# The first gated group's first layer made directly, and a finer spread of x combinations

**Profiler page.** One profiled execution on the slowest core, in us unless ns is written; L12 is line 12 of the kernel. 1 busy time (PEld: TensorE's weight loads), 2 busy tenths in 40 slices (PEclk: granted clock), 3 DMA queues, 4 the chain that ended last, 5 costly groups with the idle time before them and its releaser, 6 DMA issues.

```text
span 1350.7 us, 33125 instructions
## 1 busy us (share of the span) xinstructions
PE 1306.0 (97%) x12146; PEld 1057.2 (78%) x12146; DVE 945.2 (70%) x1842; ACT 612.8 (45%) x1335; POOL 1015.1 (75%) x1356
## 2 busy tenths in 40 slices
PE   8899999999999999999999989999999997699999
PEld 6687887887888878887877768888888886488887
DVE  6967778777777777777756566767676766666665
ACT  5644334433455534445555444343434343455542
POOL 7976766777777777777646888787878786788872
PEclk8999999999999999999999989999999999899999
DMA  5343333333334343433223220111101010010101
GB/s 163 97 147 109 121 120 120 119 122 113 116 101 132 114 151 103 130 104 101 90 83 117 71 71 31 64 36 35 61 35 62 32 41 31 0 48 24 48 1 71
DMA packets 61070, 112.57 MB, mean 83 GB/s; under 512 B 7152, under 2 KB 31984, under 8 KB 60912
## 3 DMA queue, kind: packets, MB, share of 16 engines
q1 hardware_dynamic: 60912, 110.45, 25.8%
HBM read 105.66 MB, written 4.77 MB: 82 GB/s over the span
## 4 chain that ended last, share of the span: by engine, by line
PE 88%; POOL 2%; DVE 2%; issue 1%; ACT 1%; DVEq 0%; ACTq 0%; POOLq 0%
PE psum L872 22%; PE psum L853 21%; PE psum L919 21%; PE psum L899 17%; PE psum L718 2%; PE psum L710 1%; POOL h_lo L1842 1%; PE psum L784 1%; PE psum L764 1%; PE psum L754 1%; PE psum L799 1%; DVE acc L1190 1%; PE psum L701 1%; DVE acc L1288 0%; POOL w_lo L1821 0%
## 5 line engine op out<-in xcount | busy, mean ns | idle before, releaser
L1777 POOL TENSOR_TENSOR w_lo<-w_raw,w_hi 128x384 fp32r<-128x384 f32 x288 | 290.9, 1031 | 173.2 <-ACT w_hi L1525 172.9
L1842 POOL TENSOR_TENSOR h_lo<-g,h_hi 128x512 fp32r<-128x512 f32 x144 | 185.0, 1292 | 91.3 <-ACT h_hi L1602 91.2
L1518 ACT ACTIVATE h_hi<-psum 128x512 fp32r<-128x512 f32 (+1 forms) x144 | 84.8, 589 | 313.8 <-DVE psum L1123 255.9
L1602 ACT ACTIVATE h_hi<-g 128x512 fp32r<-128x512 f32 x144 | 90.6, 634 | 233.6 <-PE psum L919 126.8
L919 PE MATMUL psum<-h_hi,w_hi 128*128 128x512 f32 x432 | 170.0, 393 | 12.8 <-POOL h_lo L1842 6.7
L872 PE MATMUL psum<-h_hi,w_hi 128*128 128x512 f32 x423 | 173.4, 410 | 0.3 <-DVE result L1161 0.3
L853 PE MATMUL psum<-x_hi,w_hi 128*128 128x512 f32 (+1 forms) x432 | 166.7, 386 | 4.1 <-issue 3.4
L919 PE MATMUL psum<-h_hi,w_lo 128*128 128x512 f32 x432 | 169.9, 393 | 0.0
L919 PE MATMUL psum<-h_lo,w_hi 128*128 128x512 f32 x432 | 169.7, 393 | 0.0
L853 PE MATMUL psum<-x_lo,w_hi 128*128 128x512 f32 (+1 forms) x432 | 166.2, 385 | 0.0
L853 PE MATMUL psum<-x_hi,w_lo 128*128 128x512 f32 (+1 forms) x432 | 166.1, 384 | 0.0
(11 more groups left out here) (151 smaller groups left out, 2910.8 us busy)
## 6 DMA issues: line engine op xcount, KB each, us to landing
w_raw<-w SPq DMA_DIRECT2D x192, 384.0 KB, 3.1
alpha_q<-qa SPq DMA_DIRECT2D x48, 256.0 KB, 3.7
k_raw<-kk SPq DMA_DIRECT2D x48, 128.0 KB, 3.4
v_sb<-v SPq DMA_DIRECT2D x48, 96.0 KB, 2.9
probs<-prob_scratch SPq DMA_DIRECT2D x12, 256.0 KB, 3.8
probs<-prob_scratch SPq DMA_DIRECT2D x4, 768.0 KB, 4.1
out<-result SPq DMA_DIRECT2D x9, 256.0 KB, 3.8
out<-xa SPq DMA_DIRECT2D x9, 256.0 KB, 2.0
```

The source lines that it names most:

```text
L1518: act.activation(h_at(h_hi, x_hi, g)[:, cols], h_bank[g % 2][:, cols], ACT.Relu if g < PLAIN else ACT.Copy).then_inc(hh_made, 1)
L1602: act.activation(h2_hi[:, b % H_RING, :], g32[:, b % G_RING, :], ACT.Copy).then_inc(block_hi_made, 1)
L1777: op = pool.tensor_tensor(w_lo[:, g % RING, cols], w_raw[:, g % RAW, cols], w_hi[:, g % RING, cols].bitcast(F32), ALU.subtract)
L1842: pool.tensor_tensor(h2_lo[:, b % H_RING, :], g32[:, b % G_RING, :], hi, ALU.subtract).then_inc(block_lo_made, 1)
```

**Timings so far.**

| what | value |
| --- | --- |
| median of 3 runs | 1350.63 us (1350.01 to 1351.38) |
| the profiled execution's own time | 1352.57 us |
| its span in the profile | 1350.7 us |
| TensorE busy | 1306.0 us, 97% |
| VectorE, ScalarE, GpSimd busy | 70%, 45%, 75% |
| mean granted clock of TensorE | 0.99 |

**Task.**

```python
def _moe_ref(x, domain_probs, w1, w2):
    p = domain_probs / (domain_probs.sum(-1, keepdims=True) + 1e-09)
    for e in range(E):
        h = np.maximum(x @ w1[e], 0.0)
        out += p[:, e:e + 1] * (h @ w2[e])

def _moe2_ref(x, w_in, w_out):
    h = x @ w_in
    relu6 = np.clip(h + 3.0, 0.0, 6.0)
    g = h * relu6 / 6.0
    return g @ w_out
```

**Modification.** Group 16 (`DIRECT`) makes its first layer as a plain 2 x 3 by 3 x 3 block product: 18 block products (54 matmuls) on raw x blocks and raw weight blocks, with no combinations, forms or mixes. The combinations of the experts' output are then first used by group 17, and are built while group 16 runs. Four raw blocks borrow the places of four combinations that are needed last. Two of the direct blocks stand ahead of the last three units of group 15. In the other border, the combinations in the last slots start one slot earlier and are spread over 12 slots; the last output tile is collected in two steps, one bank ahead of the mix that needs it; group 0 makes group 1's weight parts earlier; and the first product waits for a part of the low weights instead of all.

```diff
+DIRECT = GROUPS_E
-BUILD_FROM = SLOTS - 16
+BUILD_FROM = SLOTS - 17
-UNITS_TURN = ((1, 2), (2, 2), (0, 1), (0, 2), (2, 1), (1, 1), (0, 0), (2, 0), (1, 0))
-TURNS = (0, GROUPS_E)
-LO_DVE = (("P4", "P0", "P13", "P14", "P3", "P7"), ("P4", "P0", "P3", "P7"))
+DIRECT_BLOCKS = tuple((f, t, 2 * (2 - t) + f + 1, 0) for t in (2, 1, 0) for f in range(2))
+TURNS = (0, DIRECT + 1)
+TURN_SPLITS = ("X02", "X12", "P11", "P4", "X11", "P13", "P0", "P2", "P14", "P1", "P3", "X10", "P7", "P8", "P5", "P12",
+               "P9", "P6", "P10")
+LENT = {"X02": ("P12", (0, 2)), "X12": ("P9", (1, 2)), "X11": ("P6", (1, 1)), "X10": ("P10", (1, 0))}
+LO_DVE = (("P4", "P0", "P13", "P14", "P3", "P7"), ("X02", "X12", "P11", "P0", "P3", "X10", "P7"))
+            def direct(f, t):
...
+                for k in range(K3):
+                    wait_split(1, RAW_X[(k, t)])
+                    hi, lo = (a[DIRECT % 2][:, RAW_W[(f, k)], :] for a in (w1_hi, w1_lo))
+                    xh, xl = combined(b_hi, RAW_X[(k, t)]), combined(b_lo, RAW_X[(k, t)])
+                    for step, (a, x) in enumerate(((hi, xh), (hi, xl), (lo, xh))):
+                        mm = pe.matmul(sums[K3 * f + t], a, x, ...)
...
                 if i == 0:
                     pe.wait_ge(w1_hi_made, HI_STEPS * (q + 1))
+                    pe.wait_ge(w1_lo_made, HI_STEPS * q + 3)
+                if i == 2:
                     pe.wait_ge(w1_lo_made, HI_STEPS * (q + 1))
...
-                elif q == GROUPS_E:
-                    for n in range(NU):
-                        unit(q - 1, n)
-                    for name, *_ in PRODUCTS:
-                        product(q, name)
+                elif q == DIRECT:
+                    for n in range(2 * K3):
+                        unit(q - 1, n)
+                    direct(0, 2)
+                    direct(1, 2)
+                    for n in range(2 * K3, NU):
+                        unit(q - 1, n)
+                    direct(0, 1)
+                    direct(1, 1)
+                    direct(0, 0)
+                    direct(1, 0)
...
+            def turn_combinations():
+                accumulate(g - 2, 0)
+                accumulate(g - 2, 1)
+                combined_lo(g, "X02")
+                accumulate(g - 2, 2)
+                combined_lo(g, "X12")
+                combined_lo(g, "P11")
+                combine(g, 0, x(1, 2), x(1, 2), x(2, 2), ALU.add)
+                accumulate(g - 2, 3)
+                combine(g, 1, held(g, "P2"), x(0, 1), x(1, 2), ALU.subtract)
+                combine(g, 2, x(0, 2), x(0, 2), x(2, 2), ALU.add)
+                accumulate(g - 2, 4)
+                combine(g, 3, held(g, "P14"), x(0, 2), x(0, 1), ALU.subtract)
+                accumulate(g - 2, 5)
...
+                combine(g, 11, x(2, 2), x(2, 2), x(0, 0), ALU.subtract)
+                finish_block(DIRECT, 4)
+                combine(g, 12, x(2, 1), x(2, 1), x(0, 1), ALU.add, over="P13")
+                combine(g, 13, x(2, 1), x(2, 1), x(0, 2), ALU.subtract)
+                finish_block(DIRECT, 5)
...
                     finish_block(q, 0)
-                    if q == 0:
-                        collect(len(PHASES) - 1)
...
                     if q == 0:
-                        dve.wait_ge(out_free, K3 * len(PHASES))
+                        collect_last()
+                        dve.wait_ge(out_free, K3 * len(PHASES) - 2)
                     mix(q, 5, 10, 4, sums[3], sums[1], stage(q, 1), ALU.add)
                     finish_block(q, 1)
+                    if q == 0:
+                        collect_last(range(K3 - 1))
...
@@ scalar @@
-                if q == GROUPS_E:
-                    second_hi(q)
-                    forms_hi(q + 1, 0)
-                    forms_hi(q + 1, 1)
-                    for name in SPLITS[:-3]:
-                        combined_hi(q, name)
...
+                if q == DIRECT:
+                    turn_high()
+                    continue
...
@@ gpsimd @@
-                second_lo(q)
-                if q == GROUPS_E:
-                    for name in LO_POOL[1]:
-                        combined_lo(q, name)
...
+                if q == 0:
                     forms_lo(q + 1, 0)
                     forms_lo(q + 1, 1)
+                second_lo(q)
+                if q == DIRECT:
+                    turn_low()
+                    continue
```

More of the change, by code:

```diff
@@ L171, with blocks_of, block_number, products_before @@
 X_STEPS = 14
-TURNS = (0, GROUPS_E)
-LO_DVE = (("P4", "P0", "P13", "P14", "P3", "P7"), ("P4", "P0", "P3", "P7"))
-LO_POOL = tuple(tuple(name for name in SPLITS if name not in dve) for dve in LO_DVE)
-def units_of(g):
-    return UNITS_TURN if g == GROUPS_E - 1 else UNITS
+TURNS = (0, DIRECT + 1)
+TURN_SPLITS = ("X02", "X12", "P11", "P4", "X11", "P13", "P0", "P2", "P14", "P1", "P3", "X10", "P7", "P8", "P5", "P12",
+               "P9", "P6", "P10")
+LENT = {"X02": ("P12", (0, 2)), "X12": ("P9", (1, 2)), "X11": ("P6", (1, 1)), "X10": ("P10", (1, 0))}
+RETURNED = {"P12": 2, "P9": 2, "P6": 4, "P10": 6}
+RAW_X = {(0, 2): "X02", (1, 2): "X12", (2, 2): "P11", (0, 1): "P4", (1, 1): "X11", (2, 1): "P13", (0, 0): "P3",
+         (1, 0): "X10", (2, 0): "P7"}
+LISTS = (SPLITS, TURN_SPLITS)
+LO_DVE = (("P4", "P0", "P13", "P14", "P3", "P7"), ("X02", "X12", "P11", "P0", "P3", "X10", "P7"))
+LO_POOL = tuple(tuple(name for name in all_of if name not in dve) for all_of, dve in zip(LISTS, LO_DVE))
+RAW_W = {(0, 0): 0, (0, 1): 1, (0, 2): 14, (1, 0): 11, (1, 1): 12, (1, 2): 13}
+def blocks_of(g):
+    return DIRECT_BLOCKS if g == DIRECT else BLOCKS
+def block_number(g, f, t):
+    return NB * g + [block[0:2] for block in blocks_of(g)].index((f, t))
+def products_before(g):
+    return NP * g - (NP - NB if g > DIRECT else 0)
+def mixes_before(g):
+    return MIXES * (g - (g > DIRECT))
+def kept_before(g):
+    return len(KEPT) * (g - (g > DIRECT))
+def forms_before(g):
+    return FORM_STEPS * (g - (g > DIRECT))
 def lo_count(lists, turn, name):
@@ L196, in ring_free @@
         return 0
[L197 to L200, removed]
+    return NU * g + K3 * (K3 - blocks_of(g)[j][1])
 def carried(n):
@@ L522, in stage @@
         def stage(g, i):
-            return (xa if g <= GROUPS_E else acc)[:, 1, i, :]
+            return (xa if g <= DIRECT + 1 else acc)[:, 1, i, :]
         def combined(a, name):
-            return a[:, PLACE[name], :]
+            return a[:, PLACE[LENT[name][0] if name in LENT else name], :]
         def splits_before(g):
@@ L649, in _ @@
                         for k in range(K3):
-                            store(t, k)
+                            store(t, k, k)
             load_probs_late(0)
-            for k in range(K3):
-                store(FIRST - 1, k)
+            for i, k in enumerate((K3 - 1, *range(K3 - 1))):
+                store(FIRST - 1, k, i)
             for g in range(2, GROUPS):
@@ L874, in project, with wait_split @@
                 mm.then_inc(out_made, 1)
+            def wait_split(turn, name):
+                before = len(SPLITS) if turn else 0
+                pe.wait_ge(b_hi_made, before + LISTS[turn].index(name) + 1)
+                if name in LO_DVE[turn]:
+                    pe.wait_ge(b_lo_made, lo_count(LO_DVE, turn, name))
+                else:
+                    pe.wait_ge(b_lo_rest_made, lo_count(LO_POOL, turn, name))
+            def direct(f, t):
+                if (f, t) == DIRECT_BLOCKS[0][0:2]:
+                    pe.wait_ge(w1_hi_made, HI_STEPS * (DIRECT + 1))
+                    pe.wait_ge(w1_lo_made, HI_STEPS * (DIRECT + 1))
+                    pe.wait_ge(block_made, NB * DIRECT)
+                for k in range(K3):
[3 more added lines that the diff above has]
+                    for step, (a, x) in enumerate(((hi, xh), (hi, xl), (lo, xh))):
+                        mm = pe.matmul(sums[K3 * f + t], a, x, start=k == 0 and step == 0, stop=k == K3 - 1 and step == 2,
+                                       skip_group_check=True)
+                mm.then_inc(product_made, 1)
             def product(q, name):
@@ L1162, in collect, with collect_last @@
                     op.then_inc(out_free, 1)
+            def collect_last(banks=(K3 - 1,)):
+                dve.wait_ge(out_made, SLOTS)
+                dve.wait_ge(stored, 16 * K3 * (FIRST - 1))
+                for k in banks:
+                    dve.tensor_scalar(result[:, k, :], out_bank[k], 1.0 / 6.0, None, ALU.mult).then_inc(out_free, 1)
             def normalise(step):
@@ L1204, in x @@
                     return x_of(g)[:, t, k, :]
[L1206 to L1211, removed]
+                if part == 0 and of_experts(g):
+                    dve.wait_ge(x_hi_made, CHUNKS)
                 if part == 0:
-                    x_ready(3)
                     combine(g, 0, x(1, 2), x(1, 2), x(2, 2), ALU.add)
@@ L1244, in combinations, with x @@
                     combine(g, 9, x(1, 0), x(1, 1), x(1, 0), ALU.subtract)
```

(145 more changed lines are left out.)

109 lines of the change are left out of this document (46 added, 63 removed).

**Estimate beforehand.** TensorE was taken to bound the kernel, except at the expert-to-gated border, where a serial order cost waits and VectorE's list would then bind. 1350.6 - 14 (that border) - 3 (first border) = 1333.6, so 1334 us, range 1327 to 1343.

**After the run.** The edit saved 0.87% of the run time.

| | before | changed |
| --- | --- | --- |
| median | 1351.01 us (4 runs) | 1339.51 us (1338.67 to 1340.03, 4 runs) |
| ratio, 95% interval | | 0.9913 [0.9896, 0.9931] |
| profiled execution, time and span | 1352.57 us, 1350.7 us | 1338.67 us, 1336.9 us |

A forecast was written before the change was run, and what follows sets the result against it.

The forecast's parts named there:

- 14 us were expected at the border where the gated groups begin: Expert-to-gated border: group 17 starts some 31 us after the first accumulation instead of effectively 46; returns 15 us, counted as 14.
- 3 us at the first one: First border, 33 matmuls in 15 us at clock 0.78, 7.7 us lost: earlier collection and weight conversion should return 3 us.
- The two steps that had a price: First border: collecting one output bank ahead of the mix instead of three (1.3 us earlier), and converting weights sooner; together 3 us.
- TensorE's own bill: Late border: 54 direct matmuls on raw x instead of 45, 9 more, costing TensorE 2.0 us.
- a serial order broken up: Late border: products waited for x, VectorE's combinations, then ScalarE's and GpSimd's splits; products needing combinations now move a group later.
- what would bind: Late border: VectorE's list sets it, with 9 accumulations, 14 combinations, 7 low parts and 6 finished blocks.
- the list's length: VectorE's list at the late border: 22 operations at 0.69 us and 14 combinations at 1.11 us, 30.7 us, plus 3 us of waits.
- 3 us off: Late border: 3 us subtracted from VectorE's list for what stands behind the block that frees the first bank.
- what follows the wait: Late border, after the next group starts: some stalls will follow, so 14 us is counted of the 15 returned.
- the forecast's 46: Late border before the change: the next group effectively started 46 us after the first accumulation.
- The way to the other side: Late border: combinations and VectorE's other operations all take 1.74 us, 36 taking 62 us instead of 46; about 1364 us; slower: 0.02.

**Why the prediction was right in the total and wrong in its parts.**

The forecast was 1334 us, 1327 to 1343; the time was 1339.5 us. "Faster" held, and the saving was 11.5 us in place of 17. But the split was the wrong way round: 14 us were expected at the border where the gated groups begin, 3 us at the first one; 4.4 and 7.1 us came. That the total fell inside the range is in part luck: one part missed by 9.6 us, and 4.1 us that the other gave beyond its forecast made up for some of it.

**Main cause of the gain.** About half, the largest part that a single run shows, came from the finer spread of the x combinations over the last 17 slots. With that alone the kernel took 1344.96 us against 1350.94, 6.0 us of the 11.5 (3.5 to 7.6 by its interval). All the changes ahead of group 16 together saved 7.1 us (1343.81 us), and the direct group alone, with everything ahead of it put back, 4.4 us (1346.49 us); 7.1 and 4.4 make up the whole.

**First border: a term left out, 3 us expected, 7.1 us measured.** The forecast looked at the 15 us behind the last slot and priced two things, the collection of one output bank ahead of the mix and the earlier conversion of weights. The spread of the combinations over the last slots, though part of the change, had no term in its sum, and it gave 6.0 us. Before the change TensorE stood idle for 2.1 us between 690 and 730 us, where three engines got their work for the combinations in lumps, and for 1.8 us ahead of the first product, until GpSimd had made the last low weight form (it ended at 767.7 us, the product began at 767.8). Each was too small to stand out in a page of 33.8 us slices. With the spread both are gone. Group 0's stretch then also ran at a granted clock of 1.00 where it had averaged 0.78, but with the spread alone that gave nothing: from the first product to the first unit it took 23.7 us, 23.8 before. The two steps that had a price, with the first product's shorter wait, add 1.2 us by the medians, within the scatter, and up to 2.6 us by the traces; so their 3 us were somewhat too high or nearly right, and the runs don't tell which.

**Late border, TensorE's own bill: right.** The forecast was 9 matmuls more, 2 us, and a serial order broken up. The counts differ by 9, and GpSimd's wait for ScalarE went from 15.9 to 6.9 us.

**Late border, what would bind: right.** The forecast named VectorE's list as the limit. When the finished block on which group 17's first product waits was moved ahead of the last six combinations, the time stayed at 1339.69 us; a wait of 7.7 us became one of 8.5 us for the first mix, further down the same list. With six combinations cut to a sixteenth of their width the wait fell to 3.8 us and the time to 1335.42 us.

**Late border, the list's length: the step that failed.** The forecast was 30.7 us of work, 3 us of waits and 3 us off, so that group 17 would start 31 us after group 15's first accumulation. It started 38.1 us after it (1119.9 to 1158.0). Two terms were too small. VectorE was idle for 7.6 of the 38.1 us, not 3: it waits 4.1 us for ScalarE's high parts and 2.5 us for its gates. And the seven low parts were priced at 0.69 us, but took 1.30 us each, 4.2 us more. The price came from the kernel before, where four such operations ran while GpSimd was idle; the change set them beside GpSimd's list. The 14 combinations, priced at their stretched 1.11 us, came out at 1.04 us. That stretch is GpSimd's doing: with GpSimd's low parts there cut to a sixteenth and VectorE's instructions untouched, the in-place combinations went from 1.10 to 0.71 us, the low parts from 1.30 to 0.94 us, and the kernel to 1328.3 us; 7.2 us left VectorE's list.

**Late border, what follows the wait: left out.** The forecast gave 1 us for stalls after group 17's start. TensorE came out of 7.7 us of idleness at a granted clock of 0.50 (the 1.2 GHz level), with ten matmuls at 0.43 us each in place of 0.23, 2 us, and met three more waits of 3.1 us in sum. One of these, 1.7 us, has its cause in ScalarE, which stood 6.1 us waiting for GpSimd's late weight forms with the copies for the mixes queued behind. With GpSimd's low parts narrowed, where the wait ahead of group 17 was 1.7 us and not 7.7, group 17's first nine matmuls took 2.3 us in place of 4.2. Before the change the same point lay 46.7 us behind group 15's first accumulation, close to the forecast's 46. It is counted from 1129.4 us to 1178.2, where group 16's first unit began, less 2.0 us for the nine matmuls of group 17 ahead of that unit; they themselves ran at 1173.2 us, but TensorE then waited 2.7 us. So group 17 got going 46.7 minus 38.1, 8.6 us sooner; 4.3 us of that reached the end of the kernel in the trace, and 4.4 us by the run of that part alone (2.4 to 5.1 by its interval).

**The way to the other side.** It named the combinations running as slowly as the slowest one seen. The mechanism was there, in the low parts; it added 4.2 us to VectorE's list there, and the kernel was still faster.

**What to carry to other kernels.**

Before work is put under another stage, take the durations of its operations from a place where the same other engines are busy: an operation of 0.69 us beside an idle GpSimd was one of 1.30 us beside a busy one. When one wait looks like the place of a single operation in a list, ask what the next consumer further down that list needs; here moving the operation up moved the wait and saved nothing. And sum TensorE's small idle times over a long stretch as carefully as the one big hole: here 4 us lay in four waits of at most 1.8 us that no slice of the page showed, and they went with a change to the order of the lists alone.

**What the runs showed of the hardware.**

Where VectorE's operations have both inputs in SBUF, the runs fit a picture in which they and GpSimd's exclude one another for a whole instruction. In the changed kernel VectorE's 128x512 operations that read PSUM took 0.68 us on average at the late border; those with both inputs in SBUF took between 0.68 and 2.21 us, and the one of 2.21 us ended 0.55 us after the GpSimd operation that had started 0.17 us before it. With the width cut to 32 columns such operations still took 0.68 us on average, 0.19 us at the shortest. With GpSimd's low parts narrowed instead, full-width combinations took 0.71 us on average in place of 1.10. GpSimd pays too: its 128x768 low part took 2.30 us in one such place, against a median of 1.85 us over the whole span. The Trainium skill, "SBUF — State Buffer", section "Who interferes with whom", states this: a VectorE instruction with two SBUF inputs contends with a GpSimd instruction that reads SBUF, and the later one blocks until the first is done. The trace agrees, with the lines above.

The profile doesn't show this wait as a wait. It stands inside VectorE's busy time, so an engine that looks busy for 31 of 40 us had some 7 us of that to give back.
